# Attention and two feed-forward layers: seven products chained in one PSUM bank, projections a step later, split operands stored for layer two

### What does this kernel compute?

```python
B, N, C = (1, 6016, 256)            # d_ff = 2048, everything float32
qn = q / (norm(q, axis=1) + 1e-06);  kn = k / (norm(k, axis=1) + 1e-06)
a = softmax(kn.T @ qn / tau)         # 256 x 256
x = v @ a
h = x @ moe_w_in;   r = maximum(h, 0);  x = (moe_s * (r * r) + moe_b) @ moe_w_out
h = x @ moe2_w_in;  out = (maximum(h, 0) + alpha * minimum(h, 0)) @ moe2_w_out
```

### Which lines change?

On TensorE three intermediate sums are no longer put together from separate banks: the products A11, S2, S3 and A22 add up one after another in a single bank (`h_a`, two of them by turns), and ScalarE copies the bank out after each (`s1`, `u2`, `u3`, and at last C21). The other three products use `h_b` and `h_d`, and VectorE adds a copy to them. All four projections of a step are done in the step after. The gate of layer one is max(c, 0) * c in one VectorE pass (C21: a Relu and a Square on ScalarE). In layer two each block is carried with a sign that makes its gate max(alpha * c, c); the sign is in the copies, in the sums and in the output weights.

Layer one's output goes back into `xf`; its sums, high and low parts are made during the next run, on VectorE and ScalarE, and all seven split pairs are stored and loaded again for layer two. Before, the plain output was stored, and loaded and split during layer two. VectorE now makes the sums and low parts of layer one's tokens, and the low parts of all weights; GpSimd keeps a sum over output weights and layer two's weight sums. Buffers are laid out anew, and the startup puts the split of the first tokens between the copies of the folded weights.

```diff
@@ the queue and memory @@
+            def store_x2(run):
+                w = width(run)
+                for i, s in enumerate(X_ORDER):
+                    sp.wait_ge(out_split, PROD * run + i + 1)
+                    for part, x in enumerate((x_hi, x_lo)):
+                        sp.dma_start(x2_dram[run, s, part, :, 0:w], f32(x[run % 2][:, s, 0:w])).then_inc(x2_stored, 16)
             def load_x(run):
-                pair = run - PAIRS
-                sp.wait_ge(x_split, PROD * run)
-                for t in range(2):
-                    for b in range(CB):
-                        e = ev_at(pair, t, b)
-                        sp.wait_ge(ev_stored[e % EV], ev_uses(e % EV, e + 1))
-                        slot = ((0, 4), (B12, 6))[t][b]
-                        sp.dma_start(xf[:, slot, 0:width(run)], x2_dram[pair, t, b, :, 0:width(run)])\
-                            .then_inc(x_loaded, 16)
+                w = width(run)
+                sp.wait_ge(x2_stored, 16 * 2 * PROD * min(run - 1, PAIRS))
+                sp.wait_ge(m3_done, STEPS * (run - 1))
+                for s in X_ORDER:
+                    for part, x in enumerate((x_hi, x_lo)):
+                        sp.dma_start(f32(x[run % 2][:, s, 0:w]), x2_dram[run - PAIRS, s, part, :, 0:w]).then_inc(x_loaded[run % 2], 16)
...
@@ gpsimd @@
-            x_sums(0)
-            for i in range(PROD):
-                x_low(0, i)
-            pool.wait_ge(w1_copied, 8)
-            merge(lambda s: w1_tmp[:, 4:8, s, :])
-            for run in range(RUNS):
-                for j in range(STEPS):
-                    n = run * STEPS + j
-                    for i in range(1, STEPS):
-                        if n == ws_step(i):
-                            ws_low(i)
-                    if run == 0:
-                        add_wsum(j)
-                    if 0 <= n - SWAP < STEPS:
-                        pool.wait_ge(w2_loaded, 64 * (n - SWAP + 1))
-                        merge(lambda s: w2_tmp[:, s, :])
-                    if run + 1 < RUNS:
-                        if j == 3:
-                            x_sums(run + 1)
-                        for i in {4: (0, 1), 5: (2, 3), 6: (4, 5), 7: (6,)}.get(j, ()):
-                            x_low(run + 1, i)
+            for i in range(STEPS):
+                add_wsum(i)
+            for j in range(STEPS):
+                merge(j)
...
@@ tensor @@
             def step(run, j):
                 n = run * STEPS + j
+                a = h_a[n % 2]
+                wait(pe, c21_read, n - 1)
                 if n == STEPS:
                     pe.wait_ge(bias2_ready, 1)
-                product(run, j, 1, h_b, True).then_inc(m6_done, 1)
+                product(run, j, A11, a, True, False).then_inc(m1_done, 1)
+                wait(pe, sum_done[C11], n)
+                product(run, j, A12, h_b, True, True).then_inc(m2_done, 1)
                 if n > 0:
-                    project(*before(n), C11, first=j == 1)
-                    if j == 1:
-                        project(*before(n), C22, first=True)
-                wait(pe, sum_done[C21], n)
-                product(run, j, 2, h_c, True).then_inc(m7_done, 1)
+                    project(*before(n), C11)
+                pe.wait_ge(s1_done, n + 1)
+                product(run, j, S2, a, False, False).then_inc(m6_done, 1)
                 wait(pe, sum_done[C12], n)
-                product(run, j, 3, h_d, True).then_inc(m5_done, 1)
+                product(run, j, S1, h_d, True, False).then_inc(m5_done, 1)
                 if n > 0:
-                    project(*before(n), C21, first=False)
-                pe.wait_ge(s1_done, n + 1)
-                product(run, j, 4, h_a, False).then_inc(m2_done, 1)
+                    project(*before(n), C22)
+                pe.wait_ge(u2_done, n + 1)
+                product(run, j, S3, a, False, False).then_inc(m7_done, 1)
+                if n > 0:
+                    project(*before(n), C21)
+                    project(*before(n), C12)
                 pe.wait_ge(u3_done, n + 1)
-                product(run, j, 5, h_c, False).then_inc(m4_done, 1)
-                if n > 0:
-                    project(*before(n), C12, first=False)
+                product(run, j, A22, a, False, True).then_inc(m4_done, 1)
                 pe.wait_ge(sum_done[C22], n + 1)
-                product(run, j, 6, h_d, False).then_inc(m3_done, 1)
-                if j > 0:
-                    project(run, j, C22, first=False)
+                product(run, j, S4, h_d, False, True).then_inc(m3_done, 1)
...
@@ scalar @@
+            def copy(run, j, ready, free, dst, half, done):
                 n, w = run * STEPS + j, width(run)
-                sc.wait_ge(m1_done, n + 1)
-                wait(sc, sum_done[C12], n)
-                sc.activation(u2[:, 0:w], h_a[:, 0:w], ACT.Copy).then_inc(s1_done, 1)
-            def source(run, j, blk):
-                n = run * STEPS + j
-                if blk == C11:
-                    sc.wait_ge(m2_done, n + 1)
-                    return h_a[:, 0:width(run)]
-                sc.wait_ge(sum_done[blk], n + 1)
-                return cb[:, blk, 0:width(run)]
-            def negative(run, j, blk):
+                sc.wait_ge(ready, n + 1)
+                wait(sc, free, n)
+                f = j + half * STEPS
+                scale = sign[:, f:f + 1] if layer(run) == 1 else 1.0
+                sc.activation(dst[:, 0:w], h_a[n % 2][:, 0:w], ACT.Copy, scale=scale).then_inc(done, 1)
+            def c21(run, j):
                 n, w = run * STEPS + j, width(run)
-                src = source(run, j, blk)
-                if blk == C22:
-                    wait(sc, g_done[C21], n)
-                elif blk == C11:
-                    wait(sc, g_done[C12], n)
-                elif blk == C21:
-                    sc.wait_ge(g_done[C22], n + 1)
-                else:
-                    sc.wait_ge(g_done[C11], n + 1)
-                sc.activation(nb[:, blk in (C11, C12), 0:w], src, ACT.Relu, scale=-1.0)
-            def positive(run, j, blk):
-                n, w = run * STEPS + j, width(run)
-                src = source(run, j, blk)
-                if blk == C11:
-                    wait(sc, g_split[C11], n)
-                sc.activation(cb[:, blk, 0:w], src, ACT.Relu).then_inc(pos_done[blk], 1)
-            def square(run, j, blk):
-                n, w = run * STEPS + j, width(run)
-                sc.wait_ge(pos_done[blk], n + 1)
-                sc.activation(cb[:, blk, 0:w], cb[:, blk, 0:w], ACT.Square).then_inc(g_done[blk], 1)
+                if layer(run) == 1:
+                    copy(run, j, m4_done, g_split[C21], cb[:, C21, :], 1, c21_read)
+                    return
+                c = cb[:, C21, 0:w]
+                sc.wait_ge(m4_done, n + 1)
+                wait(sc, g_split[C21], n)
+                sc.activation(c, h_a[n % 2][:, 0:w], ACT.Relu).then_inc(c21_read, 1)
+                sc.wait_ge(c21_read, n + 1)
+                sc.activation(c, c, ACT.Square).then_inc(g_done[C21], 1)
             def g_high(n, blk):
...
+            def splits(run, j, part):
+                if 0 < run <= PAIRS:
+                    for i in OUT_HI.get(j, ((), ()))[part]:
+                        out_high(run - 1, i)
+                if run + 1 < PAIRS:
+                    for i in NEXT_HI.get(j, ((), ()))[part]:
                         x_high(run + 1, i)
             def step(run, j):
                 n = run * STEPS + j
-                out_of = run - 1 if j == 0 and 0 < run <= PAIRS else None
-                copy_m1(run, j)
+                copy(run, j, m1_done, sum_done[C11], s1, 0, s1_done)
                 if n > 0:
+                    g_high(n - 1, C21)
                     g_high(n - 1, C12)
-                splits(n)
-                if layer(run) == 0:
-                    positive(run, j, C22)
-                    square(run, j, C22)
-                    positive(run, j, C11)
-                    g_high(n, C22)
-                    square(run, j, C11)
-                    if out_of is not None:
-                        x2_out(out_of, 0)
-                    positive(run, j, C21)
-                    g_high(n, C11)
-                    x_highs(run, j)
-                    g_high(n, C21)
-                    if out_of is not None:
-                        x2_out(out_of, 1)
-                    positive(run, j, C12)
-                else:
-                    negative(run, j, C22)
-                    positive(run, j, C22)
-                    negative(run, j, C11)
-                    g_high(n, C22)
-                    positive(run, j, C11)
-                    if out_of is not None:
-                        x2_out(out_of, 0)
-                    negative(run, j, C21)
-                    positive(run, j, C21)
-                    g_high(n, C11)
-                    x_highs(run, j)
-                    g_high(n, C21)
-                    if out_of is not None:
```

(221 more changed lines are left out.)

383 lines of the change are left out of this document (174 added, 209 removed).

### Where does the old version spend its time?

One profiled execution on the slowest core, in us unless ns is written; L12 is line 12 of the kernel. 1 busy time (PEld: TensorE's weight loads), 2 busy tenths in 40 slices (PEclk: granted clock), 3 DMA queues, 4 the chain that ended last, 5 costly groups with the idle time before them and its releaser, 6 DMA issues.

```text
span 1179.7 us, 13862 instructions
## 1 busy us (share of the span) xinstructions
PE 1071.3 (91%) x4579; PEld 862.7 (73%) x4579; DVE 933.4 (79%) x1301; ACT 739.9 (63%) x1321; POOL 262.3 (22%) x204
## 2 busy tenths in 40 slices
PE   8869899999999999997879998988997998998995
PEld 7757678778778777786758776766775776776884
DVE  6868878877788788778887887788787888788775
ACT  6467566566666665665666765675765675666563
POOL 1166520311212211223450221122022023011000
PEclk9989999999999999999999998999998999999998
DMA  9701202102002010031120012003003001100101
GB/s 358 204 9 36 46 4 53 17 30 40 3 36 34 1 41 12 1 108 40 51 72 13 1 36 36 1 1 72 1 1 71 1 1 45 23 1 5 32 1 31
DMA packets 118951, 46.25 MB, mean 39 GB/s; under 512 B 100688, under 2 KB 110432, under 8 KB 118624
## 3 DMA queue, kind: packets, MB, share of 16 engines
q1 hardware_dynamic: 118752, 45.37, 14.5%
q0 software_dynamic: 128, 0.01, 0.0%
HBM read 33.04 MB, written 12.32 MB: 38 GB/s over the span
## 4 chain that ended last, share of the span: by engine, by line
DVE 36%; ACT 26%; issue 18%; PE 17%; DMA 1%; SPq 1%; ACTq 0%; DVEq 0%
ACT cb L648 11%; DVE cb L841 9%; DVE g_lo L847 7%; ACT g_hi L659 7%; DVE cb L838 5%; DVE cb L818 5%; DVE cb L812 5%; PE acc L505 4%; PE acc L433 3%; ACT x_hi L592 3%; PE acc L435 2%; PE acc L434 2%; DVE cb L830 2%; ACT nb L641 2%; ACT cb L653 2%
## 5 line engine op out<-in xcount | busy, mean ns | idle before, releaser
L433 PE MATMUL acc<-g_hi,wo_hi 128*128 128x512 f32 (+1 forms) x768 | 310.1, 404 | 64.5 <-DVE g_lo L847 59.2
L847 DVE TENSOR_TENSOR g_lo<-cb,g_hi 128x512 fp32r<-128x512 f32 (+1 forms) x384 | 291.8, 760 | 49.0 <-ACT g_hi L659 34.0
L659 ACT ACTIVATE g_hi<-cb 128x512 fp32r<-128x512 f32 (+1 forms) x384 | 237.6, 619 | 130.7 <-DVE cb L841 72.9
L435 PE MATMUL acc<-g_hi,wo_lo 128*128 128x512 f32 (+1 forms) x768 | 300.4, 391 | 0.0
L434 PE MATMUL acc<-g_lo,wo_hi 128*128 128x512 f32 (+1 forms) x768 | 300.4, 391 | 0.0
L648 ACT ACTIVATE cb<-cb 128x512 f32<-128x512 f32 (+1 forms) x288 | 176.6, 613 | 133.7 <-DVE cb L818 112.8
L382 POOL TENSOR_TENSOR x_lo<-xf,x_hi 128x512 fp32r<-128x512 f32 (+1 forms) x84 | 125.7, 1514 | 518.3 <-ACT x_hi L592 518.3
L433 PEld LDWEIGHTS acc<-g_hi,wo_hi 128*128 128x128 f32 x768 | 146.4, 191 | 126.7 <-DVE g_lo L847 93.8
L841 DVE SCALAR_TENSOR_TENSOR cb<-nb,nalpha,cb 128x512 f32<-128x512 f32 (+1 forms) x192 | 162.5, 846 | 80.8 <-ACT cb L648 78.1
L641 ACT ACTIVATE nb<-cb 128x512 f32<-128x512 f32 (+1 forms) x144 | 89.2, 620 | 125.9 <-DVE cb L818 108.7
L435 PEld LDWEIGHTS acc<-g_hi,wo_lo 128*128 128x128 f32 x768 | 146.5, 191 | 28.8
(11 more groups left out here) (115 smaller groups left out, 1182.7 us busy)
## 6 DMA issues: line engine op xcount, KB each, us to landing
qk_raw<-in_q_dram SPq DMA_DIRECT2D x10, 512.0 KB, 10.7
qk_raw<-in_k_dram SPq DMA_DIRECT2D x10, 512.0 KB, 11.5
v_raw<-in_v_dram SPq DMA_DIRECT2D x40, 128.0 KB, 3.4
x_dram<-ev SPq DMA_DIRECT2D x20, 256.0 KB, 2.1
xf<-x_dram SPq DMA_DIRECT2D x20, 256.0 KB, 3.2
out_dram<-ev SPq DMA_DIRECT2D x80, 64.0 KB, 2.2
wo_raw<-in_moe_w_out_dram SPq DMA_DIRECT2D x16, 256.0 KB, 2.8
stage<-in_moe_w_in_dram SPq DMA_DIRECT2D x2, 1024.0 KB, 10.7
```

Source lines behind the costliest of these rows:

```text
L433: pe.matmul(dst, w_hi, m_hi, start=start, stop=False, skip_group_check=True)
L435: return pe.matmul(dst, w_lo, m_hi, start=False, stop=stop, skip_group_check=True)
L659: sc.activation(g_hi[:, blk, 0:w], cb[:, blk, 0:w], ACT.Copy).then_inc(g_hi_done[blk], 1)
L847: ve.tensor_tensor(g_lo[:, blk, 0:w], cb[:, blk, 0:w], f32(g_hi[:, blk, 0:w]), ALU.subtract)\
```

### How long did it take before?

| | before |
|---|---|
| median time, us | 1182.99 |
| the profiled execution's own time, us | 1181.52 |
| its span, us | 1179.7 |
| mean granted clock of TensorE | 0.977 |
| TensorE busy, us | 1071.3 (91%) |
| VectorE busy, us | 933.4 (79%) |
| ScalarE busy, us | 739.9 (63%) |
| GpSimd busy, us | 262.3 (22%) |
| DMA, mean | 39 GB/s, 46.25 MB |
| first product of the first step starts, us | 74.7 |
| last projection starts, us | 1167.8 |

### What was predicted before the run?

TensorE almost set the pace in layer one and waited for low parts of gated values in layer two; 1183 - 79 (layer two) - 25 (layer one) + 2 (startup) = 1081 us, range 1066 to 1112.

### What happened to the run time?

Change in run time: -9.4%.

The kernel after takes 1071.2 us, median of four runs (1070.1 to 1073.63), against 1183.22 us for the kernel before: a ratio of 0.9057, 95% interval 0.9039 to 0.9076, or 112 us less.

The account below looks back on a forecast made before the run.

Parts of the forecast that it names:

- What bounded the kernel before: TensorE: almost sets the pace in layer one, 10.6 us a step for 10.2; in layer two 12.1, waiting for low parts.
- two reasons: Layer two: ScalarE makes 8 passes a step for 13; every gate's chain has a projection one step later to hide behind.
- side remark: Layer one: VectorE takes over GpSimd's sums and low parts, 0.6 to 0.68 us a pass, without GpSimd's neighbouring work; no separate gain.
- Layer two, minus 79: Layer two's steps: 47 x 1.9 = 89 us given back, less about 10 for run edges.
- Layer one, minus 25: Layer one: 46 us lost in all, of which steps with weight splits and the crossing keep about 20, so 25 gained.
- Passes of VectorE: VectorE's work per 10.2 us step: 8 to 9.1 us in layer one, tight but inside; about 7.5 in layer two.
- Startup, plus 2: Startup, with the token sums on VectorE: costs perhaps 2 us more.
- The way to the other side: In-order ScalarE and VectorE queues: late gates or splits ahead of copies cost TensorE 1.6 us a step, 1201 us; slower 0.04.

### Why was the prediction right?

It forecast 1081 us (1066 to 1112) and 1071.2 was measured.

**What bounded the kernel before.** The prediction said that TensorE almost set the pace in layer one and waited for low parts in layer two. Right: a step's 45 matmuls need 10.2 us, and ordinary steps of layer two took 10.9 us, or 11.75 where GpSimd worked beside them. The main cause of the result is that these stops, one in most steps, are gone: TensorE's idle time ahead of the first matmuls of the projections fell from 64.5 us to 0.3, it was busy for 170.0 of 170 us in the middle of either layer, and steps take 10.2 us. The prediction priced the stops of layer two by the length of the steps, 1.9 us over 10.2, and that held. The recorded idle time that it quoted beside it, 36.1 us in 440, is only 1.0 us a step: the rest is hidden in overlapping matmuls and in the clock behind long stops.

**Why the stops are gone.** The prediction gave two reasons, fewer passes and, for every block, a projection one step later to hide behind. Both count, with a third beside them:

- The order. With C22 alone projected in its own step again, the kernel after took 1145.3 us, 74 us more: in layer one TensorE waited for low parts, in layer two once a step for the copy `u2`. But the same move alone in the kernel before gave nothing (1187.5 against 1180.8 us): the stop moved on to the next block, which lost 1.36 us of cover. So not the later projection as such, but projections placed where they cover each copy and each chain.
- The passes. Leaving out the four negative passes in layer two took 27 us off the kernel before: they stood in the chain. Putting seven idle passes a step back into 40 steps of the kernel after cost 30 us.
- GpSimd. Without its token sums and low parts for layer two the kernel before took 1147.4 us, 33 us less (1180.8 beside it), 27 of them in layer two; as much idle GpSimd work in five of the six runs of layer two of the kernel after cost 13 us. The gates took 909 ns in the mean with that work and 749 ns without.

The prediction had GpSimd only as a side remark, and for layer one ("without GpSimd's neighbouring work"), yet in layer two it was worth about as much as the negatives. No run has the chained products with the old order or the old passes, so what the single bank gives by itself is not shown.

**Layer two, minus 79.** Measured minus 76.6 by the marks of the traces. Over 47 x 10.2 = 479 us it had lost 86.4 us before and loses 9.9 after; 89 and about 10 were forecast. The mechanism and both terms held. How it divides between order, passes and GpSimd was not forecast; the two removals from before, 26 and 27 us in layer two, leave some 23 for the rest, if they add, which was not tried.

**Layer one, minus 25.** Measured minus 33.4: over the same 479 us it had lost 48.9 us before (46 were forecast) and loses 15.5 after (about 20 were forecast). So weight splits and the crossing to layer two kept less than was thought. Of these 15.5 us, 6.4 are one stop of TensorE ahead of the crossing. How the gain divides is open: of the changes tried in the kernel after, only C22 in its own step touched layer one, and it lost 46 us there.

**Passes of VectorE.** For layer one "tight but inside" was forecast, 8 to 9.1 us of each 10.2. VectorE was busy 144.3 of 170 us, 85%, or 8.7 us of each 10.2, and set no stop in that stretch. For layer two about 7.5 us was forecast, with 0.68 us a pass; it was 7.9 (130.9 of 170 us), since its gates and sums took 0.74 to 0.75 us each.

**Startup, plus 2.** Measured minus 1.8: the wrong sign. The first product started at 71.8 us for 73.7, although VectorE took over the token sums. Before, TensorE had waited 7.0 us ahead of it for the copies of the folded weights; after, it came to it without a wait.

The misses, 2.4 us too much in layer two, 8.4 too little in layer one and 3.8 too little in the startup, come to about 10 us; the nearness of the total does not rest on large errors that cancel.

**The way to the other side.** The prediction's way to 1201 us was that copies queued behind late gates or high parts would stop TensorE 1.6 us a step. That named the true weak place of layer two: in every run that took some slack away from the kernel after, nearly all stops in layer two came at the product S3, for the copy `u2`, behind three high parts in ScalarE's queue. With all slack in place such copies cost 10.5 us in five stops, 6.4 of them at the change of layers, and 0.6 us behind 590 us.

### What carries over to other kernels?

When a bound engine stops once a step for a chain of small passes, moving one consumer later only moves the stop: lay out the whole cycle and see what work covers each wait. Then shorten the chain and take away whatever slows its passes; both gain time only where the cover is too short. Price a stop by the starts of the matmuls around it and not by the idle time in its row, and add the clock behind a long one. And when two kernels are compared layer by layer, take the same instruction as the mark in both: layer two's first gate stands 9.0 us behind its first product in the kernel before and 3.1 us in the kernel after, and as a mark it would have moved 6 us from one layer to the other.

### What did the runs show of the hardware?

A recorded idle time of 0.19 to 0.43 us of TensorE went with steps 0.5 to 0.7 us longer than the 10.2 of a step without a stop: 10.70 us with idle passes put back (0.19), 10.79 with C22 in its own step (0.25), 10.91 before (0.41). Such short stops left the granted clock at 1.00 (825 to 895 us of before, with stops of up to 1.14 us once a step).

GpSimd slowed only some VectorE passes. Between 700 and 900 us, with GpSimd at work for 39 us of them, the gates, which read two tiles of SBUF, took 909 ns in the mean against 749 without that work, single ones 1.78 us, and the low parts, which read two as well, 742 against 687; the sums that read one operand from PSUM took 681 to 692 ns with it and 683 to 692 without. The Trainium skill, "SBUF — State Buffer", in "Who interferes with whom", says that a VectorE instruction with two SBUF inputs contends with a GpSimd instruction that reads SBUF, and that one with a single SBUF input does not; the runs agree with both.

The kernel after moves 31 MB more by DMA (77.04 for 46.25). In its two stretches of 170 us, with 54 to 59 GB/s, TensorE had no gap.
